# W1's low parts and batch 1's pooled queries on VectorE, GpSimd's instructions in turn, and a new order of stages

### What does this kernel compute?

```python
def sm_attn(qq, kk, vv):
    s = scale * np.matmul(qq, kk.transpose(0, 1, 3, 2))
    a = np.exp(s - np.max(s, axis=-1, keepdims=True))
    return np.matmul(a / (np.sum(a, axis=-1, keepdims=True) + 1e-09), vv)

# 1. attention: pooled over groups of 4 tokens, plus a local band |i - j| < 4
q_d, k_d, v_d = (t.reshape(B, H, S // 4, 4, D).mean(axis=3) for t in (q, k, v))
out_up = np.repeat(sm_attn(q_d, k_d, v_d), 4, axis=2)
scores = np.where(mask, scale * np.matmul(q, k.transpose(0, 1, 3, 2)), -1e9)
x = out_up + softmax(scores) @ v            # then to (4, 576, 512)

# 2. Fourier mixing and a wide layer (w_ch1: 512 x 2048, w_ch2: 2048 x 512)
u = x + np.real(np.fft.fft(np.fft.fft(x, axis=1), axis=2))
un = (u - mean(u)) / np.sqrt(var(u) + 1e-06)
x = u + np.maximum(un @ w_ch1, 0.0) @ w_ch2

# 3. gated layer (w_in: 512 x 1024, w_out: 1024 x 512), conv over 3 tokens
h = np.maximum(x @ w_in, 0.0)
out = (h / (1.0 + np.exp(-conv3(h, conv_w)))) @ w_out
```

### What does the change do?

Six things differ. VectorE takes the subtraction that makes the low parts of W1's first half, a quarter (512 x 256, all four slabs of it) in one instruction, where GpSimd used one per slab; `expand` counts accordingly. VectorE also takes the pooled queries of units 4 to 7 (`PQ = 8`), with one reduction where GpSimd used three additions. In GpSimd's `pool_v`, `fold`, `fold_d` and `low_w1` each instruction waits on a semaphore for the one before it. The order of the stages is another one throughout: among others, the first loads stand in another order, and `expand.0.0` stands ahead of unit 7's `pool_k`, where it stood ahead of unit 8's. The count of warming matmuls goes from 38 to 44. The shapes of matmuls and transfers stay.

In the diff, the order is cut to its start and to the stretch of the first expands; the rest is whole.

```diff
--- before.py
+++ after.py
@@ the order, cut to its start and to the stretch of the first expands @@
-    load_q.0 load_k.0 load_c.0 load_vg.0 warm.9 flip_q.0 keep_q.0 load_q.1 pool_q.0 warm.3 flip_k.0 keep_k.0 load_k.1
-    pool_k.0 warm.3 score.0.0 load_c.1 score.0.1 load_w1.0.0 mask.0.0 pool_v.0 top_l.0.0 score_d.0 mask.0.1 exp_l.0.0
-    top_l.0.1 top_d.0 warm.1 flip_q.1 invert.0.0 keep_q.1 load_q.2 norm_l.0.0 exp_d.0 pool_q.1 warm.3 flip_k.1
...
-    load_vg.7 expand.0.0 load_vw.6 keep_k.8 exp_d.7 pool_q.8 mask.7.1 score.8.0 top_l.7.0 relu.0.0 pooled.6 exp_l.7.0
-    split.0.0 load_w2.0.3 pool_k.8 fold.4 expand.0.1 load_vw.7 invert.7.0 top_l.7.1 contract.0.0 relu.0.1 keep_up.6
-    split.0.1 exp_l.7.1 expand.0.2 norm_l.7.0 round_w2.0.1 invert.7.1 weigh.6.0 mask.8.0 norm_l.7.1 score.8.1 join.6.0
-    round_w1.0.3 norm_d.7 weigh.6.1 round_w2.0.2 flip_p.7.0 pool_v.7 join.6.1 flip_p.7.1 keep_p0.7 score_d.8 keep_p1.7
-    top_l.8.0 relu.0.2 flip_pd.7 top_d.8 fold.5 load_vg.8 contract.0.1 keep_pd.7 split.0.2 load_k.9 low_w2.0.1 exp_d.8
-    load_vw.8 expand.0.3 low_w2.0.2 pooled.7 relu.0.3 flip_q.9 keep_up.7 split.0.3 low_w1.0.3 round_w2.0.3 weigh.7.0
-    contract.0.2 join.7.0 keep_q.9 weigh.7.1 fold.6 expand.0.4 join.7.1 low_w2.0.3 contract.0.3 relu.0.4 mask.8.1
...
+    load_q.0 load_k.0 load_c.0 load_c.1 warm.9 flip_q.0 keep_q.0 load_q.1 pool_q.0 warm.3 flip_k.0 keep_k.0 load_k.1
+    pool_k.0 warm.3 score.0.0 load_vg.0 load_vw.0 score.0.1 mask.0.0 top_l.0.0 score_d.0 mask.0.1 exp_l.0.0 flip_q.1
+    top_l.0.1 load_w1.0.0 load_q.2 keep_q.1 invert.0.0 top_d.0 norm_l.0.0 exp_l.0.1 warm.4 flip_k.1 keep_k.1 pool_v.0
...
+    low_u.0.1 weigh.5.1 round_u.0.3 low_u.0.2 flip_p.6.0 low_u.0.3 invert.6.1 expand.0.0 join.5.1 norm_l.6.1 pool_k.7
+    pool_v.6 flip_p.6.1 keep_p0.6 relu.0.0 score_d.7 split.0.0 low_w1.0.1 expand.0.1 norm_d.6 load_vg.7 top_d.7
+    contract.0.0 relu.0.1 mask.7.0 keep_p1.6 fold.5 split.0.1 exp_d.7 low_w1.0.2 flip_pd.6 expand.0.2 keep_pd.6
+    top_l.7.0 mask.7.1 exp_l.7.0 top_l.7.1 pooled.6 low_w2.0.1 flip_q.8 contract.0.1 keep_q.8 load_q.9 invert.7.0
+    keep_up.6 relu.0.2 load_vw.7 norm_l.7.0 flip_k.8 exp_l.7.1 split.0.2 pool_q.8 weigh.6.0 keep_k.8 expand.0.3
+    join.6.0 load_w2.0.3 invert.7.1 pool_v.7 pool_k.8 weigh.6.1 relu.0.3 round_w2.0.2 score.8.0 join.6.1 load_vw.8
+    score.8.1 score_d.8 norm_l.7.1 flip_p.7.0 norm_d.7 top_d.8 load_k.9 flip_p.7.1 split.0.3 fold.6 contract.0.2
+    keep_p1.7 load_vg.8 keep_p0.7 exp_d.8 low_w2.0.2 flip_pd.7 expand.0.4 keep_pd.7 mask.8.0 top_l.8.0 pooled.7
+    contract.0.3 keep_up.7 relu.0.4 split.0.4 fold_d.1.0 mask.8.1 weigh.7.0 expand.0.5 join.7.0 low_w1.0.3 weigh.7.1
...
@@ -237,6 +237,8 @@
     UP = 5 * LT
     DT = Sd // 2
     DR = LT + DG
+
+    PQ = 8
     PB = D // P
     NP = B * PB
     HS = S // 2
@@ -823,7 +825,7 @@
                 half = q // NCH
                 w = ((w1aH, w1aL), (w1bH, w1bL))[half]
                 if q % NCH == 0 and m % 2 == 0:
-                    pe.wait_ge(w1L_ok[half], PB * (m // 2 + 1))
+                    pe.wait_ge(w1L_ok[half], (PB if half else 1) * (m // 2 + 1))
                 at_least(pe, hL_ok, MA * q + m)
                 for t in range(PB):
                     if m == 0:
@@ -1363,6 +1365,11 @@
                 wm = means_bank(half, i // 2)[:, QW * (i % 2):QW * (i % 2) + QW]
                 nc.vector.tensor_tensor(raw, raw, wm.unsqueeze(1).to_broadcast([P, PB, QW]), ALU.subtract).then_inc(w1c_ok[half], 1)
 
+            def low_w1(i):
+                dve.wait_ge(w1H_ok[0], i + 1)
+                nc.vector.tensor_tensor(quarter(w1aL, i), quarter(w1araw, i), quarter(w1aH, i).bitcast(F32), ALU.subtract
+                                        ).then_inc(w1L_ok[0], 1)
+
             def low_w2(half, i):
                 dve.wait_ge(w2H_ok[half], i + 1)
                 nc.vector.tensor_tensor(two((w2aL, w2bL)[half], i), two((w2araw, w2braw)[half], i),
@@ -1451,7 +1458,7 @@
                     keep_k(*args)
                 elif name == "pool_k":
                     pool_k(*args)
-                elif name == "pool_q" and args[0] < PB:
+                elif name == "pool_q" and args[0] < PQ:
                     pool_q(*args)
                 elif name == "mask":
                     mask(*args)
@@ -1481,6 +1488,8 @@
                     keep_cw()
                 elif name == "centre_w1":
                     centre_w1(*args)
+                elif name == "low_w1" and args[0] == 0:
+                    low_w1(args[1])
                 elif name == "low_w2":
                     low_w2(*args)
                 elif name == "low_u":
@@ -1592,7 +1601,7 @@
             def pool_q(n):
                 pool.wait_ge(q_kept, n + 1)
                 pool.wait_ge(d_scored, n)
-                done = 2 * (n - PB)
+                done = 2 * (n - PQ)
                 four = qkT[:, 0, :].rearrange("p (i r) -> p i r", r=FACTOR)
                 to = q_pool[:, 0:Sd]
                 nc.gpsimd.tensor_tensor(to, four[:, :, 0], four[:, :, 1], ALU.add).then_inc(q_added, 1)
@@ -1607,6 +1616,7 @@
                 at_least(pool, up_ready, n - 1)
                 eight = [v_grp[:, h].rearrange("p (kt r d) -> p kt r d", kt=2, r=FACTOR) for h in range(2)]
                 for h in range(2):
+                    at_least(pool, v_pairs, 2 * n + h)
                     nc.gpsimd.tensor_tensor(eight[h][:, :, 0:2, :], eight[h][:, :, 0:2, :], eight[h][:, :, 2:4, :],
                                             ALU.add).then_inc(v_pairs, 1)
                 pool.wait_ge(v_pairs, 2 * n + 2)
@@ -1636,18 +1646,21 @@
                 k = 3 * b + c
                 at_least(pool, folded_p, 6 * k)
                 for u, op in enumerate((ALU.add, ALU.subtract)):
+                    at_least(pool, halved_p, 2 * k + u)
                     nc.gpsimd.tensor_tensor(half_p[:, u, 0:HS], x[:, 0:HS], x[:, HS:S], op).then_inc(halved_p, 1)
-                pool.wait_ge(halved_p, 2 * k + 1)
+                pool.wait_ge(halved_p, 2 * k + 2)
                 for u, op in enumerate((ALU.add, ALU.subtract)):
+                    at_least(pool, quart_ok_p, 2 * k + u)
                     nc.gpsimd.tensor_tensor(quart_p[:, u, 0:Q4], half_p[:, 0, 0:Q4], half_p[:, 0, Q4:HS], op
                                             ).then_inc(quart_ok_p, 1)
+                pool.wait_ge(quart_ok_p, 2 * k + 2)
                 for kind in range(2):
                     dst, at, op = ODDS[kind]
-                    pool.wait_ge(halved_p, 2 * k + 2)
+                    at_least(pool, folded_p, 6 * k + 3 * kind)
                     nc.gpsimd.tensor_tensor(xs[:, c, dst:dst + Q4], half_p[:, 1, at:at + Q4],
                                             half_p[:, 1, HS - at:HS - at - Q4:-1], op).then_inc(folded_p, 1)
                     for u, (dst, at, n_out, op) in enumerate(EVENS[kind]):
-                        pool.wait_ge(quart_ok_p, 2 * k + u + 1)
+                        pool.wait_ge(folded_p, 6 * k + 3 * kind + u + 1)
                         back = quart_p[:, u, Q4 - at - n_out + 1:Q4 - at + 1][:, ::-1]
                         nc.gpsimd.tensor_tensor(xs[:, c, dst:dst + n_out], quart_p[:, u, at:at + n_out], back, op
                                                 ).then_inc(folded_p, 1)
@@ -1657,6 +1670,7 @@
                 pool.wait_ge(folded_p, 18 * b + 18)
                 at_least(pool, s2_full, 2 * PB * b)
                 for kind, cols in enumerate(KINDS):
+                    at_least(pool, g_p, 4 * b + 2 * kind)
                     nc.gpsimd.tensor_tensor(plus[:, 0, cols], xs[:, 0, cols], xs[:, 2, cols], ALU.add).then_inc(g_p, 1)
                     pool.wait_ge(g_p, 4 * b + 2 * kind + 1)
                     nc.gpsimd.tensor_tensor(xs[:, 0, cols], xs[:, 0, cols], xs[:, 2, cols], ALU.subtract).then_inc(g_p, 1)
@@ -1691,17 +1705,18 @@
                     pool.wait_ge(w1_added, 3 * i + t - 1)
                     nc.gpsimd.tensor_tensor(to, to, raw[:, t], ALU.add).then_inc(w1_added, 1)
 
-            def low_w1(half, i):
-                pool.wait_ge(w1H_ok[half], i + 1)
-                low, raw, high = (quarter(w[half], i) for w in ((w1aL, w1bL), (w1araw, w1braw), (w1aH, w1bH)))
+            def low_w1(i):
+                pool.wait_ge(w1H_ok[1], i + 1)
+                low, raw, high = (quarter(w, i) for w in (w1bL, w1braw, w1bH))
                 for t in range(PB):
-                    nc.gpsimd.tensor_tensor(low[:, t], raw[:, t], high[:, t].bitcast(F32), ALU.subtract).then_inc(w1L_ok[half], 1)
+                    at_least(pool, w1L_ok[1], PB * i + t)
+                    nc.gpsimd.tensor_tensor(low[:, t], raw[:, t], high[:, t].bitcast(F32), ALU.subtract).then_inc(w1L_ok[1], 1)
 
             nc.gpsimd.memset(half_p[:, :, HS:NK], 0.0).then_inc(halved_p_set, 1)
             nc.gpsimd.memset(quart_p[:, :, Q4:Q4 + 1], 0.0).then_inc(halved_p_set, 1)
             pool.wait_ge(halved_p_set, 2)
             for name, *args in PLAN:
```

(84 more changed lines are left out.)

123 lines of the change are left out of this document (37 added, 86 removed).

### What did one profiled run look like?

One profiled execution on the slowest core, in us unless ns is written; L12 is line 12 of the kernel. 1 busy time (PEld: TensorE's weight loads), 2 busy tenths in 40 slices (PEclk: granted clock), 3 DMA queues, 4 the chain that ended last, 5 costly groups with the idle time before them and its releaser, 6 DMA issues.

```text
span 823.4 us, 15954 instructions
## 1 busy us (share of the span) xinstructions
PE 806.7 (98%) x6402; PEld 729.9 (89%) x6402; DVE 449.7 (55%) x854; ACT 299.8 (36%) x879; POOL 282.6 (34%) x391
## 2 busy tenths in 40 slices
PE   8999979999999999999999999999999999999997
PEld 7768879999999999999999888888889899898986
DVE  6888777536554454554664131313137768577563
ACT  5664642444235322242342222222214433444332
POOL 3797994477315556010301424150500002100000
PEclk9999999999999999999999999999999999999999
DMA  8882422124043030201025101010100010100101
GB/s 198 199 209 64 114 48 60 45 46 126 2 105 70 18 129 26 77 8 46 27 77 211 64 0 64 1 64 1 64 1 1 1 52 1 51 15 0 53 1 64
DMA packets 79666, 49.51 MB, mean 60 GB/s; under 512 B 60241, under 2 KB 69481, under 8 KB 79593
## 3 DMA queue, kind: packets, MB, share of 16 engines
q1 hardware_dynamic: 77736, 44.10, 20.0%
q10 hardware_dynamic: 1856, 4.39, 1.5%
HBM read 39.04 MB, written 9.45 MB: 59 GB/s over the span
## 4 chain that ended last, share of the span: by engine, by line
PE 91%; POOL 5%; issue 1%; DVE 1%; DMA 1%; ACT 1%; DVEq 0%; ACTq 0%; POOLq 0%
PE banks L832 14%; PE banks L849 14%; PE banks L967 12%; PE banks L984 12%; PE banks L926 11%; PE banks L941 11%; PE banks L790 4%; PE banks L732 2%; PE banks L646 2%; PE banks L660 2%; PE banks L759 1%; PE banks L693 1%; PE banks L679 1%; PE banks L717 1%; DMA v_grp<-in_v 1%
## 5 line engine op out<-in xcount | busy, mean ns | idle before, releaser
L832 PE MATMUL banks<-unH,w1aH 128*128 128x256 f32 x288 | 84.8, 294 | 4.2 <-DVE hL L1378 4.2
L1515 DVE SCALAR_TENSOR_TENSOR hw<-banks,hw 128x512 fp32r<-128x512 f32 x32 | 22.1, 692 | 122.1 <-ACT hw L1149 122.1
L1739 POOL TENSOR_TENSOR accw<-accw,rstd_bc 128x512 f32<-128x512 f32 (+1 forms) x20 | 23.5, 1201 | 184.8 <-DVE remL L1572 85.2
L849 PE MATMUL banks<-hH,w2aH 128*128 128x256 f32 x288 | 84.1, 292 | 0.0
L832 PE MATMUL banks<-unH,w1aL 128*128 128x256 f32 x288 | 82.1, 285 | 0.0
L832 PE MATMUL banks<-unL,w1aH 128*128 128x256 f32 x288 | 82.1, 285 | 0.0
L849 PE MATMUL banks<-hL,w2aH 128*128 128x256 f32 x288 | 81.6, 283 | 0.0
L849 PE MATMUL banks<-hH,w2aL 128*128 128x256 f32 x288 | 81.6, 283 | 0.0
L926 PE MATMUL banks<-unw,w1bH 128*128 128x512 f32 x256 | 78.9, 389 | 0.0
L941 PE MATMUL banks<-hw,w2bH 128*128 128x512 f32 x256 | 78.9, 389 | 0.0
L1080 ACT ACTIVATE hH<-banks 128x256 fp32r<-128x256 f32 x80 | 30.6, 383 | 129.2 <-PE banks L832 129.0
...
## 6 DMA issues: line engine op xcount, KB each, us to landing
...
```

Of the source, the lines that this page charges most:

```text
L832: last = nc.tensor.matmul(bank[0][:, 0:CT], w[wp][:, t, P * m:P * m + P], (unH, unL)[xp][:, t, :], start=(t == 0 and i == 0), stop=(t == P ...
L849: last = nc.tensor.matmul(bank[1 + d // 2][:, CT * (d % 2):CT * (d % 2) + CT], w[wp][:, m, P * d:P * d + P], (hH, hL)[xp][:, m % 2, :], st ...
L1515: nc.vector.scalar_tensor_tensor(hw[:, m % 2, 1, :], wide_bank(m), 0.0, hw[:, m % 2, 0, :].bitcast(F32), ALU.max, ALU.subtract).then_inc(h ...
L1739: nc.gpsimd.tensor_tensor(accw[:, d, cols], accw[:, d, cols], rstd_bc[:, cols], ALU.mult).then_inc(scaled, 1)
```

### How long did it take before?

| | |
|---|---|
| time, median of 3 runs | 822.63 us (822.51 to 823.15) |
| the profiled execution | 825.25 us, its span 823.4 us |
| TensorE (PE) busy | 806.7 us, 98% of the span, 6402 matmuls |
| VectorE (DVE) busy | 449.7 us, 55% |
| ScalarE (ACT) busy | 299.8 us, 36% |
| GpSimd (POOL) busy | 282.6 us, 34% |
| mean granted clock | 0.995 of the upper level |
| chain that ended last | PE 91%, POOL 5%, issue 1%, DVE 1%, DMA 1% |

### What did the forecast say?

TensorE was taken to bound the kernel, with gains only in the first 150 us: 822.6 - 2.0 - 0.5 - 2.2 + 1.0 + 0.6 = 819.5 us, range 813.5 to 826.

### What happened to the run time?

About level: a run takes 0.29% less time than it did.

| | before | after |
|---|---|---|
| time, median of 20 runs | 822.49 us (821.81 to 825.72) | 820.87 us (816.99 to 823.57) |
| ratio after/before | | 0.9971, 95% interval 0.9958 to 0.9983 |
| the profiled execution, its span | 825.25 us, 823.4 us | 818.24 us, 816.4 us |
| TensorE busy | 806.7 us | 804.5 us |
| VectorE busy | 449.7 us | 447.4 us |

The account below looks back on a forecast made before the run.

Parts of the forecast that it names:

- the first gap: TensorE's 3.2 us idle between 50 and 75 us, said to hang on GpSimd's three additions for batch 1's first pooled queries.
- Only the first 150 us can give anything: After 150 us TensorE has next to no gap and loses no matmul, so time can only come from before.
- Pooled queries, 2.0 us off, as they stood in the chain at 58 us: Batch 1's first pooled queries, 50 to 75 us: one short VectorE reduction replaces three GpSimd additions, 2.0 us off.
- 0.5 us for less time at the lower clock: Window 50 to 75 us, mean granted clock 0.93: a shorter stretch at the lower clock, 0.5 us off.
- The gap of 4.2 us at 118 us, put down to the W2 low part, 2.2 us off by the new order: 100 to 150 us: W2's low part delays the next expand's split; one piece at a time between splits takes 2.2 us off.
- W1's low parts on VectorE cost 1.0 us, at 3.2 us each: 16 GpSimd pieces become four VectorE instructions of 3.2 us, three between the first splits; 1.0 us added.
- The added waits, 0.6 us: New waits between GpSimd's instructions, gaps of 0.07 us over the folds ahead of the first transform; 0.6 us added.
- The slower way, six long low parts between the first splits for 826 us: Six low parts of 3 to 6 us, instead of three, each hold TensorE a microsecond or more; slower by over 0.2%: 0.28.

### Why was the prediction right, and where its sum was not?

The forecast of a small gain, 3.1 us, held: 1.6 us were measured, and the time lies in the range. The place was right too: the gain lies in the first 150 us. The sum behind it was wrong in most of its terms, and they cancelled, so that the number came out near is in good part luck.

**The main cause.** The time falls because W1's low parts leave GpSimd. With that share alone the kernel took 819.62 us, 3.3 us less, and with the pooled queries too 818.41 us, 4.7 us less. With W1's low parts alone moved, TensorE's busy time stayed the same to 0.01 us over the first 100 us and rose from 45.8 to 49.7 us between 100 and 150 us: the 4.2 us wait for the split at 118 us closed. It closed because the last low part of W2, which stands ahead of that split, in the same order and on the same data, took 1.56 us in place of 5.98 us. (With the queries moved as well it took 1.58 us, and 1.21 us when GpSimd kept its work and only had to wait between its own instructions.)

The 5.98 us are VectorE's subtraction of two SBUF operands held back beside a busy GpSimd. The timeline of the kernel before, VectorE and then GpSimd:

```profile
115.39 5.98 DVE L1368 TENSOR_TENSOR w2aL<-w2araw,w2aH 128x1024 fp32r<-128x1024 f32 x1
```

```profile
119.69 0.59 POOL L1652 TENSOR_TENSOR xs<-quart_p 128x71 f32<-128x71 f32 x2
120.36 1.66 POOL L1660 TENSOR_TENSOR plus<-xs 128x289 f32<-128x289 f32 x1
```

GpSimd runs on until 120.28 us and makes its first pause there, of 0.08 us; VectorE ends 1.1 us later, about as long as the subtraction takes by itself, and GpSimd's next instruction takes 1.66 us, 0.8 us as a rule. The Trainium skill, "SBUF — State Buffer", section "Who interferes with whom", says that a VectorE instruction with two SBUF inputs contends with a GpSimd instruction that reads SBUF, that the ports they share are an exclusive lock, and that the order of issue decides who blocks. The traces here agree that the later one lost, and show more: VectorE was held back over some ten GpSimd instructions in a row, not over one.

Two limits belong to this. Of the GpSimd work beside that part only the first 0.5 us were W1's low parts; the rest was the fold of unit 7, which stays on GpSimd. Moving W1's low parts took 2.8 us of work out of the queue ahead of the fold, and with it changed where VectorE's part meets the fold. And a pause is not needed for VectorE to get in: with the shares moved it got in between two additions of the same fold, at 114.5 us, and in the changed kernel without the waits in turn at 99.5 us, after being held for 4 us, where GpSimd made no pause. What decides the place in an unbroken run is not shown.

The contention works the other way too. The GpSimd addition of 2.5 us, on which the forecast put the first gap, is one of 0.45 us, held back while VectorE copied and then folded unit 3 without a pause (58.45 to 60.20 us). The same form at two places of the kernel before:

```profile
42.97 0.45 POOL L1598 TENSOR_TENSOR q_pool<-qkT 128x144 f32<-128x144 f32 x1
...
57.97 2.54 POOL L1598 TENSOR_TENSOR q_pool<-qkT 128x144 f32<-128x144 f32 x1
```

**What gave 3 us of it back.** Beside the shares, each of the two other parts of the change costs time: the waits in turn 3.7 us (822.13 us), the new order 3.5 us (821.94 us). Without the shares they cost 3.4 us (826.57 us) and 8.5 us (831.48 us). Together, and with the shares, they cost 2.4 us, which leads to the 820.8 us measured. One place in the new order costs more than that: VectorE folds unit 3 ahead of a copy that TensorE waits for, a gap of 3.0 us at 61 us with TensorE's clock down behind it. With that fold moved behind the copy the kernel took 815.73 us, 2.7 us less than with the shares alone. The executions with the highest clock show the same: at 0.999 and 1.000 the kernel with shares and waits took 820.6 to 821.1 us in the old order and 816.2 to 817.4 us in the new one, but in the new one only three of 32 executions reached that clock.

**Point by point.**

- *Only the first 150 us can give anything.* Right. Neither kernel has a wait of TensorE over 0.25 us after them, and in the two profiles 4.6 us of idle time and about 1.7 us of clock, of 7.0 us, went there.
- *Pooled queries, 2.0 us off, as they stood in the chain at 58 us.* Wrong. Moved alone they changed nothing that can be measured (823.66 us, ratio 1.0013, 0.9987 to 1.0039). The wait went, others of 1.4 and 1.1 us came. In the changed kernel the gap is as wide as before, 3.0 and 2.6 us, with VectorE's fold as its cause. On top of W1's low parts the queries were worth 1.2 us (819.62 to 818.41), with intervals that just touch.
- *0.5 us for less time at the lower clock.* Wrong for the common execution. Behind the same gap the clock was down for 3.4 us in one profile of the changed kernel and for 10.2 us in another, where it was 3.4 us in the kernel before, and executions run from 817.0 us at 0.999 to 823.6 us at 0.992. What went is the second fall of the clock, from 122.2 to 125.6 us, which the forecast did not count.
- *The gap of 4.2 us at 118 us, put down to the W2 low part, 2.2 us off by the new order.* The reading of the trace was right: the part ran 5.98 us, to 121.4 us. The gap went almost wholly (0.6 us). But the means was misnamed. Moving the part behind the split in the old order gave 823.20 us, with a gap of 3.4 us at the next split; without the shares the new order made the kernel slower. The shares close it. Nor does the new order put one piece at a time between the splits: a W1 part (98.9 us) and a W2 part (101.7 us) both stand between the splits at 98.6 and 103.4 us.
- *W1's low parts on VectorE cost 1.0 us, at 3.2 us each.* The sign was wrong. The 3.2 us was a mean over instructions that had waited for GpSimd; the same form takes 1.2 us undisturbed. The price of an instruction was read from a mean whose shortest was 1.46 and longest 5.98 us.
- *The added waits, 0.6 us.* In the old order they cost 3.4 us alone and 3.7 us beside the shares; in the new order, where the term stands, no price and no gain can be told (821.94 us without them, 820.8 us with them, at like clocks the same). The term counted pauses of 0.07 us and not the trade behind them: in each pause VectorE may step in, as at 29.7 us, where GpSimd's two additions went from 1.54 to 2.53 us.
- *The slower way, six long low parts between the first splits for 826 us.* Six stand there, but only one is long (3.35 us). Without the waits in turn it is 5.28 us, and TensorE then waits 2.6 us.
- *No term at all for what the new order costs elsewhere.* It was counted as a gain only. The fold ahead of the copy cost 5.1 us, three times what the whole change gains.

What stays open: what lets VectorE or GpSimd in when the other runs without a pause; and how long TensorE's clock stays down behind a gap of this size, since two executions of one program differ in it with the same waits.
